# Routing maximum through TensorE, column sums read later, x pieces over nine steps

**Trace summary.** The page is one execution under the profiler, slowest core; times in us unless marked ns, Lnnn a source line. Parts: engine busy times, 40 slices in busy tenths (PEclk is TensorE's granted clock), DMA queues, the critical chain, the costliest instruction groups (busy, mean ns, idle before and its releaser), DMA issues.

```text
span 2289.1 us, 34798 instructions
## 1 busy us (share of the span) xinstructions
PE 2214.0 (97%) x12567; PEld 2028.4 (89%) x12567; DVE 1621.9 (71%) x3443; ACT 1046.8 (46%) x1884; POOL 1201.8 (52%) x978
## 2 busy tenths in 40 slices
PE   5699999999999999999999999999999999999999
PEld 5699999999989888888888889898888988888888
DVE  7879889889868577666676666666676666666665
ACT  5667777777633333333343333333343333333332
POOL 6756656656446234544456544544556445445443
PEclk8899999999999999999999999999999999999999
DMA  4333333333321112122122222222221322222222
GB/s 142 91 95 108 110 95 110 108 95 110 94 78 56 38 56 65 61 69 74 59 71 69 89 74 68 62 74 66 64 74 56 102 67 63 74 65 65 74 62 68
DMA packets 142011, 178.58 MB, mean 78 GB/s; under 512 B 10448, under 2 KB 112848, under 8 KB 138768
## 3 DMA queue, kind: packets, MB, share of 16 engines
q1 hardware_dynamic: 141840, 176.36, 25.3%
HBM read 171.53 MB, written 4.79 MB: 77 GB/s over the span
## 4 chain that ended last, share of the span: by engine, by line
PE 79%; DVE 9%; issue 4%; ACT 3%; POOL 3%; DMA 2%; SPq 0%; DVEq 0%; POOLq 0%; ACTq 0%
PE psum L1302 48%; PE psum L1442 28%; PE psum L1370 2%; PE psum L1348 1%; DVE gated_hi L1076 1%; DMA qk_raw<-qk 1%; DVE gated_lo L1079 1%; ACT probs L791 1%; DVE probs_t_lo L1022 1%; POOL w_pieces_lo L702 1%; DVE probs L998 1%; POOL u_lo L707 1%; DVE qk_split L1029 1%; DVE probs L1016 1%; POOL decay L673 1%
## 5 line engine op out<-in xcount | busy, mean ns | idle before, releaser
L702 POOL TENSOR_TENSOR w_pieces_lo<-w_pieces,w_pieces_hi 128x768 fp32r<-128x768 f32 x192 | 406.3, 2138 | 722.6 <-DVE w_pieces L1127 715.0
L1240 DVE SCALAR_TENSOR_TENSOR acc<-psum,route_p,acc 128x512 f32<-128x512 f32 x516 | 385.6, 749 | 239.4 <-PE psum L1302 238.9
L1302 PE MATMUL psum<-u_hi,hidden_lo 128*128 128x512 f32 x1152 | 458.5, 398 | 0.0
L1302 PE MATMUL psum<-u_lo,hidden_hi 128*128 128x512 f32 x1152 | 455.8, 396 | 0.0
L1302 PE MATMUL psum<-u_hi,hidden_hi 128*128 128x512 f32 x1152 | 450.4, 391 | 5.3 <-DVE hidden_lo L1212 4.5
L1442 PE MATMUL psum<-x_pieces_hi,w_pieces_lo 128*128 128x384 f32 x1344 | 450.3, 335 | 0.0
L1442 PE MATMUL psum<-x_pieces_hi,w_pieces_hi 128*128 128x384 f32 x1344 | 450.1, 335 | 0.0
L909 ACT ACTIVATE hidden_hi<-z 128x384 fp32r<-128x384 f32 x288 | 148.2, 524 | 420.2 <-POOL z L758 196.1
L835 ACT ACTIVATE w_pieces_hi<-w_pieces 128x768 fp32r<-128x768 f32 x192 | 183.4, 955 | 275.0 <-DMA w_pieces<-w_expert 209.8
L1442 PEld LDWEIGHTS psum<-x_pieces_hi,w_pieces_hi 128*128 128x128 f32 x1344 | 253.5, 189 | 24.3
L1442 PE MATMUL psum<-x_sums_lo,w_pieces_hi 128*128 128x384 f32 x768 | 258.8, 337 | 0.0
(11 more groups left out here) (132 smaller groups left out, 4268.2 us busy)
## 6 DMA issues: line engine op xcount, KB each, us to landing
w_pieces<-w_expert SPq DMA_DIRECT2D x192, 256.0 KB, 3.1
u_raw<-w_expert SPq DMA_DIRECT2D x96, 512.0 KB, 4.7
g_raw<-w_gated SPq DMA_DIRECT2D x24, 1024.0 KB, 5.0
qk_raw<-qk SPq DMA_DIRECT2D x64, 288.0 KB, 4.2
g_raw<-w_gated SPq DMA_DIRECT2D x24, 512.0 KB, 3.5
neg_cum_rows<-neg_cum SPq DMA_DIRECT2D x32, 288.0 KB, 4.6
out<-acc SPq DMA_DIRECT2D x18, 256.0 KB, 3.4
v_raw<-v_main SPq DMA_DIRECT2D x32, 128.0 KB, 2.1
```

What stands on the lines that cost most here:

```text
L702: pool.tensor_tensor(WL[n % 2][:, a:b, :], WR[n % 2][:, a:b, :], WH[n % 2][:, a - A22:b - A22, :].bitcast(F32), ALU.subtract).then_inc(s_w ...
L1240: dve.scalar_tensor_tensor(out=acc, in0=y, scalar=p, in1=acc, op0=ALU.mult, op1=ALU.add)\
L1302: last = pe.matmul(out_ap, a, b, start=start and i == 0, stop=stop and i == len(passes) - 1)
```

**Starting point.**

| | before |
|---|---|
| median time | 2289.36 us |
| profiled execution, its own time | 2290.94 us |
| span of its trace | 2289.1 us |
| TensorE matmul busy | 2214.0 us (97%) |
| VectorE busy | 1621.9 us (71%) |
| ScalarE busy | 1046.8 us (46%) |
| GpSimd busy | 1201.8 us (52%) |
| mean granted TensorE clock | 0.987 |

**Task.**

```python
def _moe2_ref(x, w_gate, w1, w2):
    N, D = x.shape
    E = w_gate.shape[1]
    logits = x @ w_gate
    logits = logits - logits.max()
    P = np.exp(logits)
    for _ in range(8):
        P /= P.sum(1, keepdims=True) + 1e-09
        P /= P.sum(0, keepdims=True) + 1e-09
        P *= N / E
    out = np.zeros((N, D), dtype=np.float32)
    for e in range(E):
        h = np.maximum(x @ w1[e], 0.0)
        ye = h @ w2[e]
        out += P[:, e:e + 1] * ye
    return out
```

**Patch.** The maximum over partitions is made by a transpose on TensorE, a reduction of one row on VectorE and a matmul with ones that spreads it, in place of a GpSimd all-reduce; the exponential stands a step earlier on ScalarE. The column sums are placed at spots 6 and 12 and read at spot 10 and at the beginning of the next step. The second expert's sum is joined in steps 8 and 9, three tiles in each. The pieces of x of a block are made over nine steps (or nine places of the last gated stage) in place of four.

```diff
-COLUMNS = [(1, 11), (2, 9), (2, 11), (3, 11), (4, 9), (4, 11), (5, 11), (6, 11)]
-COLUMNS_READ = [(k, spot + 1) for k, spot in COLUMNS]
-MAX_READ, FIRST_ROWS = (1, 5), (1, 9)
+COLUMNS = [(1, 6), (2, 6), (2, 12), (3, 6), (4, 6), (4, 12), (5, 6), (6, 6)]
+BEGIN = -1
+COLUMNS_READ = [(1, 10), (2, 10), (3, BEGIN), (3, 10), (4, 10), (5, BEGIN), (5, 10), (6, 10)]
+MAX_TURN, MAX_ROW, MAX_SPREAD, MAX_READ, FIRST_ROWS = (0, 5), (0, 7), (0, 9), (0, 11), (1, 1)
 ROWS_DONE = [FIRST_ROWS] + COLUMNS_READ[:-1]
 UNSCALED = 2
+MERGE = UNSCALED * QUARTERS
...
-X_ITEMS = {46: 0, 50: 1, 56: 2, 62: 3}
+X_ITEMS = {44 + 3 * n: n for n in range(9)}
...
-        X_STEPS = {NUNIT - 2 * QUARTERS + q: q for q in range(4)}
+        X_STEPS = {NUNIT - 10 + n: n for n in range(9)}
+        X_SUMS = [T1, T3, T2, T4]
+        X_HI = [B11, T1, T3, B21, T2, T4, B22]
+        X_LO = [T1, T3, T2, T4, B11, B21, B22]
+        X_SUM_AT = {0: [T1], 1: [T3], 2: [T2], 3: [T4]}
+        X_HI_AT = {0: [B11], 1: [T1], 2: [T3, B21], 3: [T2], 4: [T4], 5: [B22]}
+        X_LO_AT = {3: [T1], 4: [T3], 5: [T2], 6: [T4], 7: [B11, B21], 8: [B22]}
...
-                if k == 0:
-                    pool.wait_ge(s_mx, 1)
-                    pool.partition_all_reduce(GMX[:, 1:2], GMX[:, 0:1], PARTS, bass.bass_isa.ReduceOp.max)\
-                        .then_inc(s_ar, 1)
...
                 if n < STEPS:
                     u_hi(n)
-                if k == 1:
+                if n < STEPS:
+                    hidden_hi(n)
+                if k == 0:
                     act.wait_ge(s_nm, 1)
                     act.activation(PM[:], PM[:], ACT.Exp, bias=GMX[:, 2:3]).then_inc(s_p0, 1)
-                if n < STEPS:
-                    hidden_hi(n)
...
             def neg_max():
+
+                dve.wait_ge(s_mt, 1)
+                dve.tensor_reduce(GMX[0:1, 1:2], PS[0:1, 512 * MISC:512 * MISC + PARTS], AX.X, ALU.max)\
+                    .then_inc(s_ar, 1)
                 dve.wait_ge(s_ar, 1)
-                dve.tensor_scalar(GMX[:, 2:3], GMX[:, 1:2], -1.0, None, ALU.mult).then_inc(s_nm, 1)
+                dve.tensor_scalar(GMX[0:1, 3:4], GMX[0:1, 1:2], -1.0, None, ALU.mult).then_inc(s_ar, 1)
+
+            def neg_max_copy():
+                dve.wait_ge(s_as0, 1)
+                dve.tensor_copy(GMX[:, 2:3], bank(MISC, 1, PARTS)).then_inc(s_nm, 1)
...
-                    elif k < UNSCALED * QUARTERS - 1:
+                    else:
                         dve.tensor_tensor(first, y, first, ALU.add).then_inc(s_ea, 1)
-                    else:
-                        dve.tensor_tensor(first, y, first, ALU.add).then_inc(s_sc, 1)
-                        dve.wait_ge(s_sc, i + 1)
-                        dve.wait_ge(s_as, i + 1)
-                        dve.scalar_tensor_tensor(out=acc, in0=first, scalar=p, in1=acc, op0=ALU.mult, op1=ALU.add)\
-                            .then_inc(s_ea, 1)
...
+                    if k == MERGE:
+                        dve.wait_ge(s_as, i + 1)
                     dve.scalar_tensor_tensor(out=acc, in0=y, scalar=p, in1=acc, op0=ALU.mult, op1=ALU.add)\
                         .then_inc(s_ea, 1)
+                    if k == MERGE + i // OBANKS:
+                        dve.wait_ge(s_ea, TPS * k + i + 1)
+                        dve.scalar_tensor_tensor(out=acc, in0=ACC1[:, t, :], scalar=PM[:, 1, t:t + 1], in1=acc,
+                                                 op0=ALU.mult, op1=ALU.add).then_inc(s_sc, 1)
...
             def step(k, s, e, q):
                 n = k + 1
+                routing(k, BEGIN)
                 if k + 2 < STEPS:
                     w_sums(k + 2)
...
+                if (k, spot) == MAX_TURN:
+                    pe.wait_ge(s_mx, 1)
+                    pe.transpose(PS[0:1, 512 * MISC:512 * MISC + PARTS], GMX[:, 0:1], IDN[:]).then_inc(s_mt, 1)
+                if (k, spot) == MAX_SPREAD:
+                    pe.wait_ge(s_ar, 2)
+                    pe.matmul(bank(MISC, 1, PARTS), ONE[0:1, :], GMX[0:1, 3:4], start=True, stop=True)\
+                        .then_inc(s_as0, 1)
```

More of the change, by code:

```diff
@@ L362, in build @@
         s_le = sem("logits_out"); s_pl = sem("logits_added"); s_mx = sem("tile_max")
-        s_ar = sem("all_max"); s_nm = sem("neg_all_max"); s_p0 = sem("route_exp")
+        s_mt = sem("tile_max_turned"); s_ar = sem("neg_all_max"); s_as0 = sem("neg_all_max_spread")
+        s_nm = sem("neg_all_max_copied"); s_p0 = sem("route_exp")
         s_r = sem("row_steps"); s_p = sem("p_row_scaled"); s_cp = sem("column_sums")
@@ L710, in x_lo_pieces @@
             def x_lo_pieces(s, stage):
[L712 to L724, removed]
+                for p in X_LO_AT.get(stage, []):
+                    pool.wait_ge(s_xph, 7 * s + X_HI.index(p) + 1)
+                    hi = TCH[s % 2][:, p].bitcast(F32)
+                    if p in X_RAW:
+                        pool.wait_ge(s_xs, 4 * s + 4)
+                        ks, ts = x_half(s, *X_RAW[p])
+                        pool.tensor_tensor(XRL[:, ks, ts], XR[:, ks, ts], hi, ALU.subtract).then_inc(s_xpl, 1)
+                    else:
+                        if p in (T1, T2):
+                            pool.wait_ge(s_xs, 4 * s + (3 if p == T1 else 4))
+                        pool.tensor_tensor(TLO[s % 2][:, p - T1], TRAW[s % 2][:, p - T1], hi, ALU.subtract)\
+                            .then_inc(s_xpl, 1)
             q_lo(-1, 0)
@@ L846, in x_hi_pieces @@
                     if s == 1:
-                        act.wait_ge(s_ea, TPS * QUARTERS * UNSCALED)
-                    for p, (kh, th) in X_RAW.items():
-                        ks, ts = x_half(s, kh, th)
+                        act.wait_ge(s_sc, TPS)
+                for p in X_HI_AT.get(stage, []):
+                    if p in X_RAW:
+                        ks, ts = x_half(s, *X_RAW[p])
                         act.activation(TCH[s % 2][:, p], XR[:, ks, ts], ACT.Copy).then_inc(s_xph, 1)
-                elif stage < 3:
-                    for p, sums in ((T1, 1), (T3, 2)) if stage == 1 else ((T2, 3), (T4, 4)):
-                        act.wait_ge(s_xs, 4 * s + sums)
+                    else:
+                        act.wait_ge(s_xs, 4 * s + X_SUMS.index(p) + 1)
                         act.activation(TCH[s % 2][:, p], TRAW[s % 2][:, p - T1], ACT.Copy).then_inc(s_xph, 1)
@@ L939, in step @@
                     copy_m5(n)
-                if k == UNSCALED * QUARTERS - 1:
+                if k == MERGE - 1:
                     acc_scaled()
@@ L1109, in x_sums @@
                     dve.wait_ge(s_lp, EARLY_LOGITS + (2 if s else 0))
[L1110 to L1116, removed]
+                for p in X_SUM_AT.get(stage, []):
+                    if p in (T2, T4):
+                        dve.wait_ge(s_xs, 4 * s + X_SUMS.index(p) + (0 if p == T4 else -1))
+                    a, b = {T1: (b12, b11), T3: (b22, b12), T2: (b22, r[:, T1 - T1]), T4: (b21, r[:, T2 - T1])}[p]
+                    dve.tensor_tensor(r[:, p - T1], a, b, ALU.subtract).then_inc(s_xs, 1)
             def w_sums(n):
@@ L1181, in routing @@
                     logits_all()
+                if (k, spot) == MAX_ROW:
+                    neg_max()
                 if (k, spot) == MAX_READ:
-                    neg_max()
+                    neg_max_copy()
                 if (k, spot) in COLUMNS_READ:
@@ L1222, in add_out @@
                     dve.wait_ge(s_ea, TPS * (k - 1) + i + 1)
+                if k in (MERGE + 1, MERGE + 2):
+                    need(dve, s_sc, min(OBANKS * (k - MERGE - 1) + i + 1, OBANKS * (k - MERGE)))
                 if s == 0 and e < UNSCALED:
```

**Effect.** New time over old: 0.9924, so faster.

The kernel after takes 2270.54 us (median of four runs, 2270.17 to 2270.8) against 2288.78 us for the kernel before (four runs, 2286.0 to 2289.45, a fourth being added to the three named above): a ratio of 0.9924, 95% interval 0.9912 to 0.9936. That is 18.2 us less. The range forecast was 2266 to 2282, the likeliest time 2273.

A forecast was written before the change was run, and what follows sets the result against it. TensorE's matmuls set the pace, so only its waits and slow running can be won: routing 10 + x hand-overs 6.5 + second expert 0.5 - transpose and spreading matmul 0.5 = 16.5 us; likeliest 2273 us, range 2266 to 2282.

The forecast's parts named there:

- Three waits for row steps, 8.8 us: In the routing TensorE stands three times for row steps, 8.8 us together; of 8.8 + 5 about 10 is won.
- the allowance of 2 us for new waits: Column and row steps now come before hidden_lo and the weight sums; 2 us of new waits allowed there.
- The 4.0 us wait: Longest routing wait for a row step; should go with the maximum and exponential a step earlier, off GpSimd.
- GpSimd's pieces come in twos and threes there: In the two hand-overs of x pieces, one 4.5 us late, the first a bit less; spreading wins 6 to 7 us.
- Clock losses of about 5 us: After the routing's waits the granted clock is 0.79 and 0.89 in two 16 us stretches, costing about 5 us.
- The way to the other side: Next step's first output tile waits in five steps, clock falls: 20 us lost against 16.5 won; slower given 0.05.

**Why the prediction was right, and where it was not.**

The main cause of the 18.2 us is that TensorE, which has matmuls to do all the time in this part, stood still less: about 12 us less in the traces (row steps of the routing 7.1 us, hidden_lo 4.5, acc 0.6), and ran at the lower clock less, as three of the old waits (4.04, 2.57 and 2.12 us) were followed by 1.2 GHz. The traces put 11.5 us in the routing steps and 7.6 us in the two hand-overs, in which the x pieces of the next block are made. The prediction had 10 and 6.5 us, and 16.5 us in all.

**Three waits for row steps, 8.8 us, of which 10 us with the clock should be won: right, a little small.** 1.7 us of waiting are left, in two pieces of 0.85 us. The forecast was about 1 us each, from a wait of 2.4 us less one output tile of 1.39 us. With the column sums alone put back at their old places the kernel took 2273.83 us, 3.3 us more, and waited 2.6 us twice. What was mis-sized is the allowance of 2 us for new waits because column and row steps now stand ahead of hidden_lo: the trace after shows none. It is not for nothing, though: with the GpSimd all-reduce added to the kernel after, which makes the hidden values late, TensorE does wait 2.1 us for a hidden_lo that stands behind a column and a row step on VectorE. So 11.5 us came, not 10; that includes the joining of the second expert and the extra work of the maximum, which no run set apart.

**The 4.0 us wait was put down to the late maximum, so that it should go with an earlier one: it went, but the reason was another.** In the kernel before the exponential of the routing matrix was done at 790.77 us, and nothing waited for it. The row step stood in VectorE's order behind a hidden_lo, and that came late:

```profile
799.21 0.56 DVE L1212 SCALAR_TENSOR_TENSOR hidden_lo<-z,hidden_hi 128x384 fp32r<-128x384 f32 x1 [4.11 <-ACT hidden_hi L909]
800.98 0.85 PE L1491 MATMUL psum<-route_p,ones 128*128 128x144 f32 x2 [4.04 <-DVE route_p L1146]
```

Behind it stands a row step of 1.2 us (799.69 to 800.93 us). Ahead of it stand the high hidden values, z, and GpSimd's low parts of u and of the weights, one after another. The low parts of the weights started at 791.13 us, though the sums they need were made at 786.61 us: 4.5 us late, about as much as the whole wait. What held GpSimd was the making of the maximum: the all-reduce shows a span of 0.38 us, but GpSimd did nothing else for 13.5 us. With the all-reduce added to the kernel after, its result unused, the low parts started 3.8 us late, TensorE waited 2.1 us, the clock was 0.89 over the 16 us around that wait, and the kernel took 2273.76 us, 3.2 us more. So a run shows that the all-reduce alone delays the kernel; that it accounts for all 4.04 us of the old wait is read from the chain in the trace, and no run took it out of the kernel before alone.

**"GpSimd's pieces come in twos and threes there and hold up VectorE; spread one to a step, most of it should vanish": the gain came, 7.6 us for 6.5, but the mechanism was wrong in one step.** The holding up is real: a sum of weights on VectorE, with both operands in SBUF, takes 2.07 us in place of 0.42 us while GpSimd subtracts, about as long as one of GpSimd's pieces (1.86 us undisturbed), and so it did in the kernel before. The Trainium skill, "SBUF — State Buffer", section "SBUF: two separate sides", says that the two engines share one pair of ports as an exclusive lock, held for the whole instruction, also against a VectorE operation with two SBUF inputs where the GpSimd operation reads SBUF. The traces agree: additions that take one operand from PSUM kept their 0.74 us beside GpSimd. But the number of pieces at one place is not by itself the cause. Bunches of two, two and three low parts, with their inputs ready beforehand, took 2268.52 us, no more than the kernel after. The four old places took 2278.55 us, and the same four with only the low parts moved one place behind the sums and high parts they need took 2271.06 us. So the cause was that low parts stood at the same place as the sums and high parts that had to come before them: GpSimd idled 5.8 us (5.7 us in the kernel before), began late, and so fell on VectorE's sums of weights, which both engines' next work hangs on. That happened at two places in a row; then the bunch of three, though its inputs were ready, slowed the late hidden_lo from 0.55 to 1.49 us, and there TensorE waited 2.1 us. Without the lateness such a slowing (1.54 us with the low parts moved back) cost nothing. The nine places cure this since each low part stands at least one place behind what must come before it; that there is mostly one piece to a step is incidental.

**Clock losses of about 5 us behind the routing's waits: right in size in this trace, but they don't follow from the wait alone.** In the kernel before, the clock fell to 1.2 GHz behind waits of 4.04 and 2.57 us and stayed at 2.4 GHz behind one of 2.20 us. Of the hand-over's two waits, the one of 2.15 us was followed by 1.00, the one of 2.12 us by 0.74 and 0.50 in the next stretches of 2 us. That is most of the difference between the two hand-overs, which cost 3.0 and 4.6 us for nearly the same wait. With the four old places put back, the first hand-over's wait of 2.12 us was followed by 0.58 over the next 2 us.

**The way to the other side, that column and row steps ahead of hidden_lo make TensorE wait 2 to 3 us in each of five steps, 2293 us:** none of these waits occurred in the kernel after.

What stays open: by the medians, the three parts undone one at a time cost 8.0, 3.3 and 3.2 us, 14.5 of the 18.2 us. The medians also hold what varies ahead of the steps. From the same piece of the chain just ahead of them to the end of the span, one trace each says:

| kernel | piece starts, us | span, us | from there to the end, us | against after |
|---|---|---|---|---|
| before | 761.10 | 2289.1 | 1528.00 | +19.0 |
| after | 759.63 | 2268.6 | 1508.97 | |
| four old places for x | 759.39 | 2277.9 | 1518.51 | +9.5 |
| old places for the column sums | 757.80 | 2271.0 | 1513.20 | +4.2 |
| all-reduce added | 758.97 | 2271.7 | 1512.73 | +3.8 |
| four places, low parts one further back | 759.57 | 2268.7 | 1509.13 | +0.2 |
| bunches of low parts, fifth to seventh place | 760.12 | 2269.1 | 1508.98 | 0.0 |
| bunches of low parts, last three places | 762.76 | 2280.1 | 1517.34 | +8.4 |

By these the three parts make 17.5 of the 19.0 us. What is left, 1.5 to 3.7 us, lies in what was not undone alone (the earlier exponential and first row step, the joining in two steps, where the kernel before waits 0.6 us for acc), in how parts act together, and in how far single traces differ. The earlier first row step has a price that no run measured: in the kernel after its last piece runs beside GpSimd's subtraction, takes 2.17 us in place of 0.31 us, and lies in the chain that ended last.

**What to carry to other kernels.**

Where an engine's work is filled into a loop's slack, don't put a piece at the same place as what it must wait for on another engine: here it started late and ran into what came next. One place of distance was worth 7.5 us, while the size of the bunch was worth nothing measurable once its inputs were ready. Before a wait is put down to the value that it is for, look at what stood ahead of that value's maker in its engine's order. Price a custom GpSimd instruction by the gap between its neighbours and not by its recorded span, and look at what is queued behind it. On a TensorE-bound stretch, list the few waits of TensorE with the clock behind each; 12 us of waiting gave 18 us of time.

**What the runs showed of the hardware.**

- The GpSimd all-reduce over partitions of one column shows 0.38 us, but the engine did nothing else for 13.5 us in the kernel before and 13.6 us in the run that added it: 5.5 us ahead of its record and 7.6 us behind it, both with no releaser. Of the gap behind it, 4.5 and 3.8 us passed with the next work's inputs ready.
- VectorE's sum of 128x256 values from SBUF took 0.42 us alone and up to 2.10 us beside GpSimd; the reverse shows too, as GpSimd's two pieces took 4.54 us there and 3.98 us where they met only hidden_lo.
- Nearly equal waits of TensorE (2.15 and 2.12 us; 1.81 and 1.81 us) were each followed by the full clock once and by half of it once. What decides between them no run here shows.
